# Splitting the ramp MLP's input weights once, in the gated MLP's rounds, and fetching them per pair through DRAM

## The edit

The seven combined and split weight tiles of each pair are made once, one pair in each of the eight rounds (`prep` at slots 5 to 15, in round 0 at 10 to 20), into one pair of tiles, and stored to a DRAM scratch (`store_w2`, from SyncE's queue). Pair 0 is made in the last round and stays in its tiles. In the ramp no `prep` is left: GpSimd's queue fetches hi and lo of each later pair, in two parts each (the first four and the last three products), so four transfers a pair. The order of weights in the tile follows the order of the products. The output weights of pair 0 are loaded and cut in the last round, and the last three `project` steps are put between the products of the first pair; the two small PSUM banks that the ramp uses, and places in SBUF, are chosen to make that possible.

```diff
-W_OF = {"P1": 0, "P2": 1, "P4": 2, "P5": 3, "P6": 4, "P7": 5, "P3": 6}
+W_OF = {"P1": 0, "P2": 1, "P5": 2, "P6": 3, "P7": 4, "P3": 5, "P4": 6}
+FIRST = 4
...
-            at[2].append(("load_w2", 0))
-            at[4].append(("load_w2", 1))
-            for k in range(7):
-                at[5 + 2 * k].append(("prep", 0, k))
...
+            at[4].append(("load_wo3", 0))
+            for c in range(2):
+                at[8 + 2 * c].append(("cut_wo3", 0, c))
+        if r == 0:
+            at[1].append(("load_w2", 0))
+        if r < B - 1:
+            at[15].append(("load_w2", r + 1))
+        for k, slot in enumerate((5, 6, 7, 9, 11, 13, 15) if r else (10, 11, 12, 13, 15, 19, 20)):
+            at[slot].append(("prep", r, k))
+        at[17 if r else 21].append(("store_w2", r))
...
+        if r == B - 1:
+            self.left, self.unsent = waiting, unsent
+            return
...
     def ramp(self):
...
-        for q in range(2):
-            self.put("load_wo3", q)
+        self.put("load_wi", 1)
         for q in range(PAIRS):
             block = q // NPAIR + 1
             if q:
                 self.product(q - 1, "P4")
                 self.put("sum", q - 1, 3)
+                if q < PAIRS - 1:
+                    self.put("load_wi", q + 1)
             self.product(q, "P1")
             self.put("keep", q, 0)
             if q:
                 self.passes(q - 1, 3)
-            self.prep(q + 1, 0)
-            self.prep(q, 5)
...
+            if q == 0:
+                self.project(self.left[0], self.unsent)
+            elif (q - 1) % NPAIR:
                 self.unit(q - 1, 0)
...
+            else:
+                self.project(self.left[1], self.unsent)
...
+            else:
+                self.project(self.left[2], self.unsent)
+                for n in self.unsent:
+                    self.put("send_x3", B - 1, n)
+                for n in range(1, 3):
+                    self.put("load_wo3", n)
...
+                elif name == "load_wi":
+                    n, = args
+                    early_done(q)
+                    q.wait_ge("wi_out", 32 * NPAIR)
+                    if n > 1:
+                        q.wait_ge("product", made(n - 2, "P4"))
+                    for half, products in (("a", slice(0, FIRST)), ("b", slice(FIRST, 7))):
+                        for part, tile in enumerate((wi_hi[n % 2], wi_lo[n % 2])):
+                            e.dma_start(tile[:, products, :, :], w2_dram[pair(n)[0], part][:, products].bitcast(F32R)
+                                        ).then_inc(sems[f"wi_{half}{n % 2}"], 16)
...
+                elif name == "store_w2":
+                    i, = args
+                    q.wait_ge("wi_hi", 4 * (i + 1))
+                    q.wait_ge("wi_lo", 4 * (i + 1))
+                    for part, tile in enumerate((wi_hi[0], wi_lo[0])):
+                        e.dma_start(w2_dram[pair(i + 1)[0], part], tile.bitcast(F32)[:, :, :, :]
+                                    ).then_inc(sems["wi_out"], 16)
```

More of the change, by code:

```diff
@@ L181, in round @@
             s = r * SLOTS + slot
+            self.last_banks = len(self.bank_free)
             self.put("hidden", s, banks=(("silu", s + 1), ("y_ready", s + 1)))
@@ L197, in round @@
         self.put("cut_y", (r + 1) * SLOTS - 1)
-        for s in waiting + [(r + 1) * SLOTS - 1]:
+        waiting.append((r + 1) * SLOTS - 1)
+        if r == B - 1:
+            self.left, self.unsent = waiting, unsent
+            return
+        for s in waiting:
             self.project(s, unsent)
@@ L244, in ramp @@
                 self.passes(q - 1, 3)
-            self.prep(q + 1, 0)
-            self.prep(q, 5)
-            if q + 2 < NPAIR:
+            if 0 < q and q + 2 < NPAIR:
                 self.put("load_wo3", q + 2)
-            if q and (q - 1) % NPAIR:
+            if q == 0:
+                self.project(self.left[0], self.unsent)
+            elif (q - 1) % NPAIR:
                 self.unit(q - 1, 0)
@@ L256, in ramp @@
             self.passes(q, 0)
-            self.prep(q + 1, 1)
-            self.prep(q, 6)
-            if q < NPAIR:
+            if 0 < q < NPAIR:
                 self.put("cut_wo3", q, 0)
@@ L273, in ramp @@
             self.passes(q, 1)
-            self.prep(q + 1, 2, 3)
-            if q + 2 < PAIRS:
-                self.put("load_w2", q + 2)
             if block < BLOCKS and q % NPAIR in (3, 4, 5, 6):
@@ L284, in ramp @@
             self.passes(q, 2)
-            self.prep(q + 1, 4)
-            if q < NPAIR:
+            if 0 < q < NPAIR:
                 self.put("cut_wo3", q, 1)
@@ L308, in program @@
     x3_dram = nc.dram_tensor("x3_scratch", (P, KM, TOK), F32, kind="Internal").ap()
+    w2_dram = nc.dram_tensor("w2_scratch", (NPAIR, 2, P, 7, 2, P), F32, kind="Internal").ap()
     order = Order()
@@ L338, in program @@
         wi_hi = [sb("wi_hi0", [P, 7, 2, P], F32R)]
-        wi_mix, wi_lo = [[x] for x in sb_pair("wi_lo0", [P, 7, 2, P])]
+        wi_mix, wi_lo0 = sb_pair("wi_lo0", [P, 7, 2, P])
+        wi_lo = [wi_lo0]
         one, two = gated_mem, attention_mem
@@ L356, in program @@
         w_raw = ring("w_raw", 2, [P, NP, 2, BC], F32, one)
[L357 to L361, removed]
+        g_hi, g_lo, a_hi, a_raw, a_lo = [], [], [], [], []
+        for n in range(2):
+            g_hi.append(sb(f"g_hi{n}", [P, KA, BANK], F32R, one))
+            g_lo.append(sb(f"g_lo{n}", [P, KA, BANK], F32R, one))
+            a_hi.append(sb(f"a_hi{n}", [P, KA, S], F32R, one))
+            for tiles, x in zip((a_raw, a_lo), sb_pair(f"a_lo{n}", [P, KA, S], one)):
+                tiles.append(x)
+            if n == 0:
+                woh = sb("woh", [P, FT, DM], F32R, one)
+                wo_raw, wol = sb_pair("wol", [P, FT, DM], one)
         yh = ring("yh", YH, [P, HALF], F32R, one)
@@ L375, in program @@
         wi_hi.append(sb("wi_hi1", [P, 7, 2, P], F32R))
-        for tiles, x in zip((wi_mix, wi_lo), sb_pair("wi_lo1", [P, 7, 2, P])):
-            tiles.append(x)
+        wi_lo.append(sb("wi_lo1", [P, 7, 2, P], F32R))
         gh = ring("g3h", GR, [P, TT], F32R)
         ramp_raw, gl = ring_pair("g3l", GR, [P, TT])
-        woh3 = sb("wo3h", [P, NF, DM], F32R)
-        wo3_raw, wol3 = sb_pair("wo3l", [P, NF, DM])
+        woh3 = ring("wo3h", NPAIR, [P, 2, DM], F32R)
+        first_wo3 = right_pair("wo3l0", [P, 2, DM])
+        wo3_raw, wol3 = zip(first_wo3, *[sb_pair(f"wo3l{n}", [P, 2, DM]) for n in range(1, NPAIR)])
         for tiles, x in zip((x_raw, xl), sb_pair("xl1", [P, 7, 2, TT])):
             tiles.append(x)
-        acc2 = banks[2:]
+        last = order.last_banks % NBANK
+        sums = bank[(last + 2) % NBANK], bank[(last + 3) % NBANK]
+        acc2 = [bank[last], bank[last + 1], *acc]
         def pair(q):
@@ L414, in gated_done, with early_done, first_wo3_free, x3_sent @@
             q.wait_ge("x3_added", KM * B * NB * HALVES)
-            for n in range(2):
+        def early_done(q):
+            attention_done(q)
+            q.wait_ge("built", B * NB)
+            q.wait_ge("gate_val", 2 * PERCHUNK * (B * NB - 1))
+            x3_sent(q, 0, 1)
+        def first_wo3_free(q):
+            attention_done(q)
+            q.wait_ge("y_ready", (B - 1) * SLOTS)
+        def x3_sent(q, *slots):
+            for n in slots:
                 q.wait_ge(f"x3_{n}", 16 * (B * HALVES // NX3))
@@ L425, in attention_done @@
             q.wait_ge("turned2", GROUPS * B)
-        def x3_sent(q):
-            for n in range(NX3):
-                q.wait_ge(f"x3_{n}", 16 * len(range(n, B * HALVES, NX3)))
         def tiles_of(g):
@@ L569, in tensor @@
                     q.wait_ge("x_lo", 7 * (n // NPAIR) + c + 1)
-                    q.wait_ge("wi_lo", 4 * n + (1, 1, 2, 2, 3, 3, 4)[c])
+                    if n == 0:
+                        q.wait_ge("wi_lo", 4 * NPAIR)
+                    else:
+                        q.wait_ge(f"wi_{'a' if w < FIRST else 'b'}{n % 2}", 32 * ((n + 1) // 2))
                     if product == "P1":
-                        q.wait_ge("y_ready", B * SLOTS)
+                        q.wait_ge(*order.bank_free[order.last_banks - 2])
                         q.wait_ge("kept", 4 * n)
@@ L579, in tensor @@
                     elif product == "P2":
-                        q.wait_ge("y_ready", B * SLOTS)
+                        q.wait_ge(*order.bank_free[order.last_banks - 1])
                         q.wait_ge("sum", 4 * n)
@@ L587, in tensor @@
                         q.wait_ge("sum", 4 * n + 3)
-                    ps = bank[0 if product in ("P1", "P6", "P7") else 1]
+                    ps = sums[product not in ("P1", "P6", "P7")]
                     three(ps[:, 0:TT], [(wi_hi[n % 2][:, w, k, :], wi_lo[n % 2][:, w, k, :], xh[:, x, k, :],
@@ L594, in tensor @@
                     b, i, t = n // NPAIR, n % NPAIR, 4 * n + k
-                    f, tokens = pair(n)[k % 2], k % 3 > 0
+                    f, tokens = k % 2, k % 3 > 0
```

(85 more changed lines are left out.)

## The program it belongs to

```
p_packed = softmax(scale * p @ k.T) @ v            # per batch entry (8) and head (8), 576 tokens, width 64
x = softmax(scale * q @ p_packed.T) @ p_packed     # -> 4608 x 512
g = x @ w_gate;  x = (silu(g) * (x @ w_val)) @ w_out        # gated MLP, d_ff 1536
h = x @ w_in                                                # ramp MLP, d_ff 2048
g = where(h >= 1, h, where(h <= -1, 0, (h + 1)**2 / 4))
return g @ w2_out
```

## The kernel as it stood

| | before |
|---|---|
| time, median of 3 runs | 1539.25 us (1537.93 to 1539.83) |
| profiled execution: time / span | 1537.86 us / 1536.0 us |
| PE busy (TensorE matmuls) | 1500.3 us, 98% |
| DVE (VectorE) | 888.9 us, 58% |
| ACT (ScalarE) | 799.6 us, 52% |
| POOL (GpSimd) | 669.9 us, 44% |
| chain that ended last | PE 89%, ACT 4%, DVE 4%, POOL 1% |
| DMA, mean over the span | 92 GB/s |

### Its profile

The page is one execution under the profiler, slowest core; times in us unless marked ns, Lnnn a source line. Parts: engine busy times, 40 slices in busy tenths (PEclk is TensorE's granted clock), DMA queues, the critical chain, the costliest instruction groups (busy, mean ns, idle before and its releaser), DMA issues.

```text
span 1536.0 us, 27175 instructions
## 1 busy us (share of the span) xinstructions
PE 1500.3 (98%) x10520; PEld 1345.8 (88%) x10520; DVE 888.9 (58%) x1743; ACT 799.6 (52%) x1721; POOL 669.9 (44%) x641
## 2 busy tenths in 40 slices
PE   5999999999999999999999999999999999999999
PEld 3899889989899898999989988888988988998897
DVE  3565665756556565566746565474565547457443
ACT  3534333333333433333376776676667567667665
POOL 1532232312313232233267665565555556556564
PEclk8999999999999999999999999999999999999999
DMA  9524333334332423133142131122103013012101
GB/s 325 171 89 147 118 117 117 114 119 145 119 133 86 151 95 114 56 120 119 32 156 65 40 106 34 42 69 72 39 28 124 28 42 110 28 42 69 42 28 41
DMA packets 151487, 141.74 MB, mean 92 GB/s; under 512 B 9536, under 2 KB 138560, under 8 KB 151360
## 3 DMA queue, kind: packets, MB, share of 16 engines
q1 hardware_dynamic: 151360, 140.01, 27.9%
HBM read 121.11 MB, written 18.87 MB: 91 GB/s over the span
## 4 chain that ended last, share of the span: by engine, by line
PE 89%; ACT 4%; DVE 4%; POOL 1%; issue 1%; DMA 1%; SPq 0%; DVEq 0%; ACTq 0%
PE bank L453 81%; PE bank L537 3%; ACT xh L709 1%; DVE xl L875 1%; PE bank L467 1%; PE bank L504 1%; PE bank L487 1%; DVE g_lo L814 1%; PE bank L476 1%; ACT root L723 1%; PE bank L525 1%; ACT g3h L733 1%; PE bank L514 1%; DVE total L886 1%; POOL wi_lo L956 1%
## 5 line engine op out<-in xcount | busy, mean ns | idle before, releaser
L943 POOL TENSOR_TENSOR yl<-yl_raw,yh 128x288 fp32r<-128x288 f32 x192 | 155.1, 808 | 464.1 <-ACT yh L684 464.1
L965 POOL TENSOR_TENSOR g3l<-g3l_raw,g3h 128x384 fp32r<-128x384 f32 x192 | 206.3, 1075 | 306.3 <-ACT g3h L733 306.3
L886 DVE TENSOR_TENSOR total<-bank,kept 128x384 f32<-128x384 f32 x192 | 106.7, 556 | 321.1 <-ACT kept L716 184.3
L679 ACT ACTIVATE yl_raw<-bank 128x288 f32<-128x288 f32 x192 | 78.9, 411 | 339.7 <-PE bank L453 339.7
L453 PE MATMUL bank<-xh,wi_hi 128*128 128x384 f32 x672 | 228.9, 341 | 11.6 <-DVE total L886 7.0
L453 PE MATMUL bank<-yh,woh 128*128 128x288 f32 x768 | 238.6, 311 | 0.0
L453 PE MATMUL bank<-a_hi,g_hi 128*128 128x288 f32 x768 | 228.9, 298 | 0.0
L453 PE MATMUL bank<-xl,wi_hi 128*128 128x384 f32 x672 | 227.4, 338 | 0.0
L453 PE MATMUL bank<-xh,wi_lo 128*128 128x384 f32 x672 | 226.9, 338 | 0.0
L453 PE MATMUL bank<-a_hi,g_lo 128*128 128x288 f32 x768 | 226.7, 295 | 0.0
L453 PE MATMUL bank<-wo3h,g3l 128*128 128x512 f32 x576 | 226.5, 393 | 0.0
(11 more groups left out here) (87 smaller groups left out, 2947.5 us busy)
## 6 DMA issues: line engine op xcount, KB each, us to landing
w_raw<-w_gate SPq DMA_DIRECT2D x48, 512.0 KB, 3.5
w_raw<-w_val SPq DMA_DIRECT2D x48, 512.0 KB, 4.5
wi_raw<-w_in SPq DMA_DIRECT2D x96, 256.0 KB, 3.2
k_in<-kT SPq DMA_DIRECT2D x16, 576.0 KB, 5.1
q_in<-qT SPq DMA_DIRECT2D x16, 576.0 KB, 7.2
x_scratch<-x SPq DMA_DIRECT2D x16, 576.0 KB, 3.4
out<-o_sb SPq DMA_DIRECT2D x36, 256.0 KB, 2.3
v_in<-v_rows SPq DMA_DIRECT2D x8, 1024.0 KB, 7.4
```

What stands on the lines that cost most here:

```text
L679: e.activation(y[s % YH][:, :], bank[j % NBANK][:, 0:HALF], ACT.Tanh, scale=0.5).then_inc(sems["tanh"], 1)
L886: e.tensor_tensor(total[t % 2][:, :], bank[0 if k == 1 else 1][:, 0:TT], kept[(0, 2, 1, 3)[k]][:, :], ALU.add).then_inc(sems["sum"], 1)
L943: e.tensor_tensor(yl[s % YH][:, :], y[s % YH][:, :], yh[s % YH][:, :].bitcast(F32), ALU.subtract).then_inc(sems["yl"], 1)
L965: e.tensor_tensor(gl[t % GR][:, :], ramp_raw[t % GR][:, :], gh[t % GR][:, :].bitcast(F32), ALU.subtract).then_inc(sems["gl"], 1)
```

## Expected

The prediction took TensorE as the bound and counted its waits: 6 us back at the ramp's turns plus 4 at the seam minus 2 in the rounds, 8 us less, 1531 us, range 1525 to 1538.

## Measured

Faster: a run takes 1.1% less time than it did.

The kernel took 1522.15 us after the change (median; 1521.4 to 1523.52) against 1538.78 us before (1537.93 to 1539.83): a ratio of 0.9892, 95% interval 0.9881 to 0.9904, or 16.6 us less. The forecast was 1531 us, 1525 to 1538.

The account below looks back on a forecast made before the run.

Parts of the forecast that it names:

- What bounds: Whole kernel: TensorE bounds it, busy 98% of the span, so removed weight work is worth only TensorE's waits for it.
- The turns: Ramp, turns of the five later blocks: TensorE waits 6.2 us for sums, 1.5 for split weights; about 6 back.
- The reason given for the turns: At the turns, input cuts and weight preparation crowd three engines; ScalarE has two 616 ns passes less in each pair.
- The seam: Seam: 5.1 us of idle and slow clock; projections between first products and early output weights give about 4 back.
- a clock of 0.50: Seam: granted clock 0.50 in three of four 2 us windows after an idle stretch, counted as 2.5 us more.
- The price in the rounds: Eight rounds: a GpSimd preparation pass of 1403 ns delays lo parts, costing 0.25 us a round, 2 us.
- The rival, weights or lo parts late from GpSimd: Late GpSimd deliveries make TensorE wait 0.4 us in each of 47 pairs, 19 us, about 1550 us; chance of slower 0.09.

## Review

### Why the prediction was right in direction and too small

**The main cause.** The change gained 16.6 us because TensorE lost about 2.2 us at each later turn between two blocks of the ramp (3.3 at the first), 11.9 us in five turns, and now loses nothing there; the other 5 us come from the seam between the two MLPs. At a turn, VectorE's input cuts and its four weight-combining passes ran beside GpSimd's splitting passes, several of them were drawn out, and the sum that TensorE waits for stood behind them in VectorE's order: it started 8.0 to 8.6 us after the pair's first product, and starts 4.4 us after it now. With the preparation's passes put back at the turns of the kernel after, on tiles that nothing else uses, VectorE's alone cost nothing (1521.72 us against 1522.15), VectorE's and ScalarE's almost nothing (1522.95), VectorE's and GpSimd's 15 us (1536.99), all three 23 us (1545.0). That is more than the 11.9 us that the turns had lost: the passes put back don't wait for each other, GpSimd also issues transfers, and at some turns the clock fell. GpSimd's passes alone were not run.

**What bounds: right.** The prediction took TensorE as the bound and counted only its waits. In the middle of a block a pair takes 15.50 to 15.72 us with or without the preparation, though 9.1 us of passes on three engines left it (1.7 on VectorE, 2.2 on ScalarE, 5.2 on GpSimd).

**The turns: right place, mis-sized, and this is the step that failed.** The prediction read 7.7 us of TensorE's waits in the ramp (6.2 for sums, 1.5 for split weights) and expected 6 back; 11.88 came. Of the 8.6 us by which the whole forecast fell short, 5.9 lie here, 1.1 at the seam and the rest in the price booked for the rounds. Three things make up the 5.9 us between them. First, and most of it (3.6 us), the idle time shown isn't the time lost. A matmul's record lasts 0.34 to 0.39 us while matmuls start 0.17 to 0.23 us apart in a full stream, so each wait hides its first 0.16 us or so: where the trace of before shows 1.18 us of idle, the next matmul came 1.34 us late. After a wait the next start also comes late (0.25 to 0.28 us instead of 0.17). So the traces show 8.3 us of idle time in all, and by starts 11.9 us were lost. Second, 0.6 us of idle time put down to no releaser was left out. Third, the prediction kept back 1.7 us for waits that stay, and none stayed: after 780 us the new kernel shows no wait of TensorE at the large matmuls.

**The reason given for the turns: right in outline, not in the engine.** It spoke of three crowded engines and priced ScalarE's two passes of 616 ns. ScalarE's passes aren't what it takes: with them put back beside VectorE's the kernel lost almost nothing, and without them, with GpSimd's, it lost 15 us; they made that worse by 8 us. With only the sum moved ahead of the four combining passes, the kernel before took 1534.01 us instead of 1538.63, and its turns 5.1 us less: that much of their 11.9 us hung on the order, and the wait for weights that GpSimd delivers late then grew from 1.5 to 3.0 us. Taking the work away removes both.

The Trainium skill says, in "SBUF — State Buffer", section "Who interferes with whom", that a VectorE instruction with two SBUF inputs contends with a GpSimd instruction that reads SBUF, and that the ports which the two engines share are an exclusive lock. The traces agree: the two-input passes of 0.41 us became 1.24, 1.40 and up to 2.37 us beside GpSimd's, and the sums, which read one input from PSUM, stayed at 0.54 to 0.56 us in the same turns. They also show the blocking itself. In the trace of before, from 700 us on, 26 of VectorE's combining passes and 9 of its input cuts took over 1.25 times their shortest time, and every one of them ended a fixed time after the end of a GpSimd pass: 0.28 or 0.29 us for the combining passes, 0.81 or 0.82 for the cuts. In the turn at 1020 us GpSimd's passes ended at 1021.35 and 1022.79 us, and the two drawn-out combining passes beside them at 1021.63 and 1023.06.

**The seam: 4 us forecast, 5.05 measured, for other reasons.** The prediction gave the gain to projections between the first products as well as to the early output weights. With the projections put back ahead of the first product the kernel took 1521.33 us, the same, and the seam 31.1 us against 30.8. It also booked 2.5 us to a clock of 0.50 after the idle stretch, and that term was nearly empty. In the run of the kernel before with the sum moved at the later turns, which leaves the seam as it was, the profiled execution had the clock at 1.00 there, and the seam took 35.60 us instead of 35.82 (one execution each). Rows of that run at the seam (length, then busy us and instructions of PE, PEld, DVE, ACT, POOL; clock; DMA):

```profile
772.00:774.00 2.00, 1.30 (x6) 1.01 (x6) 0.69 (x2) 2.00 (x5) 1.29 (x2) 1.00 1.14 345
774.00:776.00 2.00, 0.99 (x6) 0.99 (x6) 0.30 (x1) 1.63 (x4) 1.74 (x2) 1.00 0.20 73
```

As many matmuls (6) ran in such a window at full clock as at half (6 and 5 before): TensorE waited longer instead. The waits set the pace: 2.1 us in the kernel before for a copy of a product by ScalarE, 0.7 for a sum and 0.2 for the second pair's split weights. ScalarE there, in order of time, and the matmul that waited:

```profile
770.48 0.63 ACT L738 ACTIVATE wo3h<-wo3l_raw 128x512 fp32r<-128x512 f32 x1 [0.65 <-DMA wo3l_raw<-w_out]
771.01 0.85 ACT L716 ACTIVATE kept<-bank 128x384 f32<-128x384 f32 x2
...
771.63 0.41 PE L453 MATMUL bank<-xh,wi_hi 128*128 128x384 f32 x1 [2.10 <-ACT kept L716]
```

It stood there on the first output weights' transfer, ahead of two of the copies (`kept`) that TensorE needed; just before, from 768.90 to 769.83 us, it had made hi parts for the second pair. Both are gone from this place in the new kernel, and each held up the copies by about 1 us (0.93 and 1.18), an estimate from these times. Whether the earlier output weights or the removed preparation of the second pair gave the 5 us was not tried apart, so the cause of this part stays open between the two.

**The price in the rounds: 2 us forecast, nothing to be seen.** The eight rounds took 723.63 us before and 724.03 after, but in the five other runs that have the change's rounds unaltered they took 723.42 to 723.53. Another 0.41 us lies ahead of the first gated matmul, where the runs of this study differ by up to 1.9 us among themselves (32.7 to 34.6), so neither is put down to the change.

**The rival, weights or lo parts late from GpSimd (19 us): not seen.** TensorE has no wait for weights after 780 us. Four transfers a pair occupy GpSimd for 2.2 us (0.55 each), less than the 5.2 us of passes that they replace (1.62 + 2 x 1.40 + 0.75). They land 4.0 to 6.0 us after their issue (medians), with a pair of about 15.5 us to do it in.

### What to carry to other kernels

When waits are summed up from a profile to price a change, take the distance from one matmul's start to the next and compare it with the same spot in an undisturbed stretch; idle time before a matmul is a lower bound. A stage that costs nothing in the steady state can cost at its turns: compare pairs, tiles or blocks by their starts, and look there for passes that stand ahead of a wanted result on the same engine. Before VectorE and GpSimd are given work side by side, see how long each one's passes are alone and together.

### What the runs showed of the hardware that was not expected

- VectorE passes with both inputs in SBUF took 0.41 us (128 x 256) and 0.95 us (128 x 768) alone, and up to 2.37 and 2.06 us beside GpSimd passes. Each drawn-out pass of the kernel before ended 0.28 or 0.29 us (128 x 256) or 0.81 or 0.82 us (128 x 768) after the end of a GpSimd pass. Over the whole run the 42 input cuts took 49.4 us of VectorE before and 39.5 us after.
- A granted clock of 0.50 (the 1.2 GHz level) cost hardly anything where TensorE was waiting anyway: the seam took 35.82 us with it and 35.60 us without, one execution each. Where a full stream of matmuls followed it did cost: with VectorE's and GpSimd's passes put back at the turns, a stretch of 3.13 us took 4.2 to 4.7 us at the three turns where the clock fell.
